# Splitting u into its two fp32r parts in the gate phase instead of in the down phase (first two token blocks)

### What does this kernel compute?

```python
scores = (q @ k.T) / sqrt(D)                      # 4 x 8 heads, 576 tokens, D = 64
scores = where(causal, -1e9, scores + minimum(-(cum_i - cum_j), 0))   # cum = cumsum(max(s, 0))
x = softmax(scores) @ v                           # -> 2304 tokens x 512
x = x / sqrt(mean(x * x) + 1e-6) * rms_g
for w_gate, w_val, w_out in (mlp1, mlp2):         # 512 -> 1536 -> 512
    g, val = x @ w_gate, x @ w_val
    u = g * sigmoid(g) * val
    x = u @ w_out
```

### What was edited?

In phases 0 to 3 all twelve rows of u now have their own split buffers (`u_sp1` grows from 3 to 12), and the unsplit rows become a ring of three (`u_raw1` shrinks from 12 to 3). Gate step b splits row b - 1 on ScalarE (after its Tanh) and on VectorE (after it has made u row b); row 11 is split in the first down step. The other down steps of these phases split weights only. To make room, `cum_bc` and the load into it shrink from 576 to 512 columns. Phases 4 to 7 keep their order.

```diff
-            cum_bc = [sb(one, f"cum_bc{i}", [P, 2, S]) for i in range(2)]
+            cum_bc = [sb(one, f"cum_bc{i}", [P, 2, FULL * P]) for i in range(2)]
...
-            u_raw1 = sb(one, "u_raw1", [P, FT, W])
-            u_sp1 = [sb(one, f"u_sp1_{i}", [P, 2, W], F32R) for i in range(U_RING)]
+            u_sp1 = [sb(one, f"u_sp1_{i}", [P, 2, W], F32R) for i in range(FT)]
+            u_raw1 = sb(one, "u_raw1", [P, U_RAW, W])
...   VectorE
-                elif kind == "G" and c == 0 and b in (10, 11):
-                    u_lo(a, b - 10)
                 elif kind == "u":
...
+                    if a * FT + b >= U_RAW:
+                        dve.wait_ge(u_hi_done, a * FT + b - U_RAW + 1)
+                        dve.wait_ge(u_lo_done, a * FT + b - U_RAW + 1)
...
-                elif kind == "D":
+                    if b:
+                        u_lo(a, b - 1)
+                elif kind == "D" and winograd(a):
                     u_lo(a, b + 2)
+                elif kind == "D" and b == 0:
+                    u_lo(a, FT - 1)
...   ScalarE
                 if winograd(ph):
...
+                    down_read(n - U_RING, act)
                 else:
-                    act.wait_ge(u_done, q0[ph] + (f + 1) * halves(ph))
-                if n >= U_RING:
-                    down_read(n - U_RING, act)
+                    act.wait_ge(u_done, q0[ph] + f + 1)
...
-                    if b in (10, 11):
-                        u_hi(a, b - 10)
...
                     nc.scalar.activation(t[:, :], psum[:, bank, 0:W], ACT.Tanh, scale=0.5).then_inc(th_done, 1)
+                    if b:
+                        u_hi(a, b - 1)
                 elif kind == "D":
-                    wo_hi(a * FT + b + 2)
-                    u_hi(a, b + 2)
+                    if winograd(a):
+                        wo_hi(a * FT + b + 2)
+                        u_hi(a, b + 2)
+                    else:
+                        if b == 0:
+                            u_hi(a, FT - 1)
+                        wo_hi(a * FT + b + 2)
...
-                            act.wait_ge(u_lo_done, a * FT + OUT_ROWS)
+                            act.wait_ge(u_lo_done, (a + 1) * FT)
```

More of the change, by code:

```diff
@@ L389, in sb @@
             return stack.enter_context(nc.sbuf_tensor(name, shape, dt))
-        GV_RING, WO_RING, U_RING = 2, 3, 3
+        GV_RING, WO_RING, U_RING, U_RAW = 2, 3, 3, 3
         x_t = sb(ctx, "x_t", [P, KT, XCOLS])
@@ L453, in attention_moe_program @@
         out_sb1 = [u_flat[:, n * DM:(n + 1) * DM] for n in range(2)]
-        OUT_ROWS = 3
         s_in, cum, zeros = (sq_sum[0:HEADS, n * S:(n + 1) * S] for n in range(3))
@@ L460, in raw_tiles, with u_raw @@
             return raw[raw_places[raw_use[kind, n - n % 2]]][:, n % 2, :, :].rearrange("p t f -> p (t f)")
-        def u_raw(ph):
-            return u_raw1 if phases[ph][0] < STAGE1 else u_raw2
+        def u_raw(ph, f):
+            return u_raw2[:, f, :] if winograd(ph) else u_raw1[:, f % U_RAW, :]
         def u_sp(ph, f):
-            return (u_sp1 if phases[ph][0] < STAGE1 else u_sp2)[f % U_RING]
+            return u_sp2[f % U_RING] if winograd(ph) else u_sp1[f]
         def out_sb(ph, a):
@@ L786, in load_cum @@
                 for hh in range(2):
-                    sp.dma_start(cum_bc[p % 2][:, hh, :], cum_dram[2 * p + hh:2 * p + hh + 1, :].to_broadcast([P, S])
+                    sp.dma_start(cum_bc[p % 2][:, hh, :], cum_dram[2 * p + hh:2 * p + hh + 1, 0:FULL * P].to_broadcast([P, FULL * P])
                                  ).then_inc(cum_loaded[p % 2], 16)
@@ L1021, in u_lo @@
                 us = u_sp(ph, f)
-                nc.vector.tensor_tensor(us[:, LO, :], u_raw(ph)[:, f, :], us[:, HI, :].bitcast(FP32), ALU.subtract
+                nc.vector.tensor_tensor(us[:, LO, :], u_raw(ph, f), us[:, HI, :].bitcast(FP32), ALU.subtract
                                         ).then_inc(u_lo_done, 1)
@@ L1133, in _ @@
                     apart(dve)
-                    nc.vector.scalar_tensor_tensor(out=u_raw(a)[:, b, c * W:(c + 1) * W], in0=psum[:, bank + 1, 0:W], scalar=0.5,
+                    nc.vector.scalar_tensor_tensor(out=u_raw(a, b), in0=psum[:, bank + 1, 0:W], scalar=0.5,
                                                    in1=t[:, :], op0=ALU.mult, op1=ALU.mult).then_inc(u_done, 1)
-                elif kind == "D":
+                    if b:
+                        u_lo(a, b - 1)
+                elif kind == "D" and winograd(a):
                     u_lo(a, b + 2)
+                elif kind == "D" and b == 0:
+                    u_lo(a, FT - 1)
                 elif kind == "US":
@@ L1279, in u_hi @@
                     act.wait_ge(u2_done, step2(ph, f) + 1)
+                    down_read(n - U_RING, act)
                 else:
-                    act.wait_ge(u_done, q0[ph] + (f + 1) * halves(ph))
-                if n >= U_RING:
-                    down_read(n - U_RING, act)
-                nc.scalar.activation(u_sp(ph, f)[:, HI, :], u_raw(ph)[:, f, :], ACT.Copy).then_inc(u_hi_done, 1)
+                    act.wait_ge(u_done, q0[ph] + f + 1)
+                nc.scalar.activation(u_sp(ph, f)[:, HI, :], u_raw(ph, f), ACT.Copy).then_inc(u_hi_done, 1)
             def split_hi(ph, name):
```

### Where does the old version spend its time?

How to read it: one execution, slowest core, us unless ns; L and a number is a source line. 1 busy time by engine, 2 the same in 40 slices (tenths; PEclk the granted TensorE clock), 3 DMA queues, 4 the chain that set the end, 5 groups by cost and what they waited for, 6 DMA issues and landing times.

```text
span 1119.9 us, 19203 instructions
## 1 busy us (share of the span) xinstructions
PE 1073.6 (96%) x6152; PEld 958.9 (86%) x6152; DVE 703.6 (63%) x1325; ACT 612.2 (55%) x1315; POOL 709.3 (63%) x758
## 2 busy tenths in 40 slices
PE   7988999999899999998599999999999999999998
PEld 3656998997788888886499999999779999999986
DVE  5655455436544764456778754887886885488742
ACT  3776455555555665565355643655645564365632
POOL 3674575755566775674578783587845878358731
PEclk9988999999999999999799999999999999999999
DMA  5753554444445543422212232122231223212211
GB/s 138 185 146 93 141 145 127 110 129 125 149 120 139 164 126 98 128 85 76 84 57 76 72 97 59 38 76 74 85 115 48 72 65 101 65 39 76 74 41 57
DMA packets 183618, 109.05 MB, mean 97 GB/s; under 512 B 64800, under 2 KB 163104, under 8 KB 183520
## 3 DMA queue, kind: packets, MB, share of 16 engines
q1 hardware_dynamic: 182304, 107.53, 34.2%
q10 hardware_dynamic: 1216, 0.30, 0.1%
HBM read 103.00 MB, written 4.79 MB: 96 GB/s over the span
## 4 chain that ended last, share of the span: by engine, by line
PE 81%; DVE 8%; issue 4%; ACT 2%; POOL 2%; DMA 1%; ACTq 0%; SPq 0%; DVEq 0%; POOLq 0%
PE psum L1652 30%; PE psum L1486 20%; PE psum L1612 18%; PE psum L1559 3%; PE psum L1577 3%; PE psum L1539 2%; DVE u_sp L1022 2%; DVE sq_sum L1104 1%; PE psum L1504 1%; PE psum L1567 1%; DVE x_t L1146 1%; PE psum L1528 1%; PE psum L1545 1%; DVE probs L1090 1%; DVE x_t L1045 1%
## 5 line engine op out<-in xcount | busy, mean ns | idle before, releaser
L1652 PE MATMUL psum<-b_sp,a_sp 128*128 128x384 f32 x2016 | 355.3, 336 | 7.7 <-issue 4.0
L1652 PEld LDWEIGHTS psum<-b_sp,a_sp 128*128 128x128 f32 x2016 | 350.5, 189 | 12.1 <-issue 7.4
L1612 PE MATMUL psum<-xs,gv_sp 128*128 128x384 f32 x1152 | 234.7, 347 | 0.0
L902 POOL TENSOR_TENSOR wo_sp<-raw,wo_sp 128x512 fp32r<-128x512 f32 x96 | 133.4, 1393 | 117.7 <-ACT wo_sp L1273 117.6
L1612 PEld LDWEIGHTS psum<-xs,gv_sp 128*128 128x128 f32 x1152 | 194.9, 188 | 9.6 <-issue 6.1
L1022 DVE TENSOR_TENSOR u_sp<-u_raw,u_sp 128x384 fp32r<-128x384 f32 (+1 forms) x96 | 128.0, 1335 | 96.0 <-ACT u_sp L1284 94.9
L1486 PE MATMUL psum<-wo_sp,u_sp 128*128 128x512 f32 x648 | 159.6, 405 | 14.3 <-DVE u_sp L1022 14.3
L895 POOL TENSOR_TENSOR gv_sp<-raw,gv_sp 128x1024 fp32r<-128x1024 f32 x48 | 116.0, 2417 | 81.3 <-ACT gv_sp L1266 80.9
L1486 PEld LDWEIGHTS psum<-wo_sp,u_sp 128*128 128x128 f32 x648 | 122.9, 192 | 48.5 <-DVE u_sp L1022 19.2
L1486 PE MATMUL psum<-u_sp,wo_sp 128*128 128x384 f32 x864 | 160.8, 341 | 0.6 <-DVE u_sp L1022 0.6
L1486 PEld LDWEIGHTS psum<-u_sp,wo_sp 128*128 128x128 f32 x864 | 150.4, 188 | 3.4 <-issue 1.9
(11 more groups left out here) (114 smaller groups left out, 1459.0 us busy)
## 6 DMA issues: line engine op xcount, KB each, us to landing
raw<-in_moe_w_gate SPq DMA_DIRECT2D x96, 256.0 KB, 3.0
raw<-in_moe_w_val SPq DMA_DIRECT2D x96, 256.0 KB, 3.4
raw<-in_moe_w_out SPq DMA_DIRECT2D x96, 256.0 KB, 3.0
cum_bc<-cum_scratch SPq DMA_DIRECT2D x30, 288.0 KB, 4.4
cum_tail<-cum_scratch SPq DMA_DIRECT2D x30, 144.0 KB, 3.8
k_raw<-in_k SPq DMA_DIRECT2D x32, 128.0 KB, 2.4
v_f<-in_v SPq DMA_DIRECT2D x32, 128.0 KB, 2.4
q_raw<-in_q SPq DMA_DIRECT2D x30, 128.0 KB, 2.9
```

The costliest lines, as they stand in the source:

```text
L902: nc.gpsimd.tensor_tensor(wo_sp[n % WO_RING][:, LO, :], raw_tiles("wo", n), wo_sp[n % WO_RING][:, HI, :].bitcast(FP32), ALU.subtract).then ...
L1612: mm = nc.tensor.matmul(psum[:, bank, 0:W], w_sp[:, w, int(g), kt, :], x_sp[:, x, kt, c * W:(c + 1) * W], start=kt == 0 and (w, x) == PASS ...
L1652: mm = nc.tensor.matmul(psum[:, bank, 0:W], a_sp[n % GV_RING][:, w, A_PLACE[a_name], kt, :], b_sp[:, x, B_PLACE[b_name], kt, :], start=fre ...
```

### How long did it take before?

| | before |
|---|---|
| time, median of 3 runs | 1121.14 us (1119.87 to 1121.73) |
| profiled execution: its own time | 1121.92 us |
| profiled execution: span | 1119.9 us |
| PE busy / DVE busy / ACT busy / POOL busy | 96% / 63% / 55% / 63% |
| mean granted TensorE clock | 0.986 of full speed |
| PE's share of the chain that ended last | 81% |

### Did it help?

Change in run time: -0.69%.

The changed kernel takes 1113.22 us (median of 4 runs, 1112.57 to 1113.85), against 1121.19 us for the kernel before in the same set of runs. The ratio is 0.9931, with a 95% interval of 0.9919 to 0.9944: faster by 8.0 us, or 0.7%. The profiled execution of the changed kernel took 1112.99 us, with a span of 1111.0 us, and the one of before had a span of 1119.9 us. In the new file the matmuls of the down parts stand in L1495 instead of L1486, and the splits of u keep L1022.

A forecast was written before the change was run, and what follows sets the result against it. PE sets the pace in gate parts, but waits for u_lo in the down parts of phases 1 and 3. Small waits (7 us, almost whole), 5 of 7.3 us and 1 us of clock: about 12.5 off 1121, hence 1108.5 us, range 1102 to 1117.

The forecast's parts named there:

- PE should stay full in the gate parts: Gate parts: PE, busy for all 80 us in 300 to 380 us, stays full after taking over the splits.
- the forecast's bound of 16 us in a gate part: Gate parts: eleven splits of up to 1.45 us add at most 16 us, taking DVE from 41 to at most 57 us.
- The rival, in which the splits hold up the softmax: Gate parts: PE waits about 0.4 us in some 44 steps, 18 us in all; end about 1127 us; slower 0.07.
- The small waits, 7 us, go almost whole: Down parts of phases 1 and 3: PE's small waits for u_lo, 7 of 14.3 us, vanish almost whole.
- 5 of the 7.3 us come back: Phase 3's down part: 5 us of PE's longest u_lo wait, 7.3 us, are won; the last weights may hold some.
- the 6 us of VectorE's saved splits: Down parts: the next block's preparation moves forward by DVE's saved splits, roughly 6 us.
- The clock returns some 1 us: Down parts of phases 1 and 3: the clock, at 0.92 and 0.95 of full speed, returns some 1 us once PE idles less.

### Why the forecast had the right direction and too large a size

The main cause of the outcome is that PE no longer waits for the splits of u in the down parts of phases 1 and 3, in which u is multiplied by w_out while the next block is prepared. There the splits stood, on ScalarE and VectorE, in line with that preparation. Before, PE waited 14.3 us for VectorE's LO parts of u between 180 and 620 us; after, not at all, and these two down parts are 4.65 and 4.40 us shorter, which is the whole gain (8.0 us in the median, 8.9 in the spans). With only VectorE's LO part moved back into the down part the kernel took 1116.16 us, a ratio to before of 0.9968 where the change has 0.9931. So a little under half of the gain comes from ScalarE's copies being out of the way, and a little over half from VectorE's splits.

Point by point:

- *"PE should stay full in the gate parts."* Right. The time from phase 2's first gate matmul to the norm in phase 3's down part was 215.00 us before and 215.14 after, with no wait of PE between 300 and 500 us. The cost on VectorE was below the forecast's bound of 16 us in a gate part: its busy time went from 37.15 us in 79 (296 to 375 us) to 46.21 in 82 (293 to 375 us). Only nine of the eleven splits in a gate part are new, since rows 0 and 1 were split there before. The rival, in which the splits hold up the softmax, didn't come about.
- *"The small waits, 7 us, go almost whole."* Right as far as the waits go: of 7.0 us, 1.8 are left (8.2 - 6.4), now for GpSimd's splits of w_out. But the 2.1 us of this in phase 3 were not won by themselves. They brought PE sooner to the long wait that follows, which ends when its releaser does, and the forecast's sum counted the small waits and 5 us of the long one side by side.
- *"5 of the 7.3 us come back."* This is the step that failed. The long wait went only from 7.29 to 6.38 us, with GpSimd in the place of VectorE. The forecast said that a late w_out row might hold PE, and then let the whole chain in front of it move forward by the 6 us of VectorE's saved splits. Counted from the norm's first matmul of phase 3, the ScalarE copy of that row came only 2.7 us sooner (21.63 in place of 24.32 us), and GpSimd's splits of the last two rows ended 2.4 us sooner (25.92 in place of 28.33). Before, they had ended at 540.43 us, 1.6 us ahead of VectorE's last split of u (541.51 + 0.55 us). The two together are about the 3.9 us by which PE's last 18 matmuls start sooner (26.07 in place of 30.01 us), and with 0.46 us by which these got shorter (6.15 to 5.69 us) that is phase 3's gain of 4.40 us. The rows are GpSimd's splits before, and ScalarE's copy after:

```profile
536.92 3.51 POOL L902 TENSOR_TENSOR wo_sp<-raw,wo_sp 128x512 fp32r<-128x512 f32 x2
```

```profile
529.14 0.61 ACT L1278 ACTIVATE wo_sp<-raw 128x512 fp32r<-128x512 f32 x1
```

- What kept the chain, first: the ScalarE copy of the last w_out row started 7.37 us after the end of the norm's scaling of x before (536.42 - 529.05), and 7.57 us after it now (529.14 - 521.57). In between stand GpSimd's sums of the next block's weights, 5.0 us before and 5.4 after, which the change doesn't touch. With the change and these sums moved behind the last w_out rows, PE's wait fell from 6.38 to 1.60 us, and the kernel took 1108.16 us, a ratio to before of 0.9893 (the change alone 0.9931). But of the 5.6 us by which PE came to the next phase earlier, 3.1 were given back there: the wait for the next weights grew from 1.9 to 4.3 us, and PE's matmuls took 2 us longer.
- What kept the chain, second: the end of the norm's scaling itself came only 2.9 us earlier after the norm's first matmul (14.06 in place of 16.95 us), though the reciprocals ahead of it started 3.9 us earlier and splits of some 1.5 us behind them were gone. What took most of it back is read from the trace alone, and was not tried by itself: the eight scalings took 7.45 us after, and 3.25 + 2.19 = 5.44 us before. Rows of these scalings (min/median/max in ns), before and after:

```profile
L1146 DVE SCALAR_TENSOR_TENSOR x_t<-x_t,g_col,sq_sum x8: 604/606/1666, 523.2 to 528.5; 128x384 f32<-128x384 f32 x8
```

```profile
L1151 DVE SCALAR_TENSOR_TENSOR x_t<-x_t,g_col,sq_sum x8: 605/616/1651, 514.1 to 521.0; 128x384 f32<-128x384 f32 x8
```

  A scaling takes 0.6 us alone, and up to 1.65 us when a GpSimd split of w_out (1.3 to 1.6 us) runs beside it. Before, one such split fell into the scalings; after, three did, at 514.94, 517.00 and 519.06 us. Two more collisions at 1.05 us each make up the 2.0 us. On this the Trainium skill, page "SBUF — State Buffer", section "SBUF: two separate sides", says that VectorE with two inputs in SBUF and a GpSimd operation that reads SBUF lock a shared port pair, and that whichever starts first holds it for its whole instruction while the other waits. These durations agree with that: no scaling grew by more than the 1.5 us of the split beside it.
- *"The clock returns some 1 us."* Not shown. Around phase 1's down part the granted clock went from 0.96 to 1.00 of 2.4 GHz, and its 108 matmuls from 27.9 to 26.1 us. But the kernel before with only the order of phase 4's sums changed, whose phase 1 is that of before, had 1.00 there too. Its 108 matmuls took 26.8 us, its waits for u_lo were longer (4.7 us in place of 3.8), and its down part was only 0.49 us shorter than before (27.43 in place of 27.92). So the fall there was no steady part of the kernel before, and was worth about 0.5 us. In phase 3's down part the clock stayed low (0.92 before, 0.91 after), since the long wait stayed. Busy time from 255 to 300 us before, before with the sums later, and after (the clock behind POOL's column):

```profile
255.00:300.00 45.00, 39.30 (x182) 31.88 (x180) 29.24 (x34) 22.28 (x44) 23.88 (x19) 0.96 0.43 124
255.00:300.00 45.00, 39.20 (x189) 31.61 (x188) 26.84 (x35) 23.61 (x47) 25.21 (x23) 1.00 0.40 121
255.00:300.00 45.00, 42.29 (x214) 35.27 (x211) 20.10 (x33) 21.78 (x42) 27.28 (x26) 1.00 0.46 137
```

- The measured sum is therefore, in phase 1's down part, 2.8 us of waits (3.8 for u_lo before, 1.0 for w_out after) and 1.8 us in its 108 matmuls, and in phase 3's the 3.9 us of the earlier start and 0.5 us behind it: 9.0 in all, against 8.9 in the spans. The forecast had 12.5: 5 for the long wait, 1 for the clock and some 6.5 for the small waits.

### What carries over to other kernels?

A wait is put down to whoever came last. Before pricing its removal, look at who would come second: here a GpSimd split ended at 540.43 us, 1.6 us before the split that released PE, and that bounded the gain of the long wait unless its own chain moved too (it moved by 2.4 us). To judge whether that chain moves, follow it engine by engine, for time saved on VectorE shortens only the links that VectorE carries. Small waits ahead of a long one on the same engine are not added to it: what they give back is waited for at the long one, unless its releaser moves by as much. And moving work to where an engine has slack cost next to nothing here (0.14 us), with nine more splits in each gate part, where PE was full and VectorE and ScalarE, with the splits, were busy for 46.21 and 52.51 of 82 us.

### What did the runs show of the hardware?

The granted clock of TensorE fell to half (0.50 of 2.4 GHz) during the long wait in phase 3's down part, and PE came out of it at 1.2 GHz. Busy time by stretch of the changed kernel (PE first, the clock behind POOL's column):

```profile
524.00:527.00 3.00, 2.45 (x11) 1.61 (x9) 3.00 (x3) 1.67 (x3) 2.82 (x3) 1.00 0.32 85
527.00:530.00 3.00, 0.21 (x1) 0.00 (x0) 3.00 (x3) 1.18 (x3) 2.84 (x3) 0.94 0.30 90
530.00:533.50 3.50, 0.00 (x0) 0.00 (x0) 3.50 (x3) 0.49 (x1) 3.44 (x3) 0.50 0.00 0
533.50:536.00 2.50, 2.42 (x6) 1.97 (x7) 1.62 (x2) 0.00 (x0) 0.00 (x0) 0.50 0.52 148
536.00:539.00 3.00, 3.00 (x14) 2.45 (x13) 0.93 (x2) 2.37 (x5) 0.34 (x1) 0.93 0.40 139
```

PE did nothing from 527.2 to 533.58 us. The clock was 0.50 from 530 to 536 us and rose again between 536 and 539 us (0.93). The 18 matmuls behind this wait took 5.69 us. With the change and GpSimd's sums of the next weights moved behind the last w_out rows, the wait was 1.60 us, the clock stayed at 1.00, and the same 18 matmuls took 4.37 us:

```profile
526.00:529.00 3.00, 2.71 (x12) 2.27 (x13) 3.00 (x3) 0.00 (x0) 2.80 (x3) 1.00 0.54 157
```

So a wait of 6.4 us cost another 1.3 us behind it, which no row of waits shows. A shorter wait did not cost less: in the kernel before with the same sums later, PE waited 4.23 us, and its 18 matmuls took 6.00 us.
